# Reordering VectorE, SP and ScalarE work in the attention stage of a fused mLSTM and expert kernel

**Profiler page.** How to read it: one execution, slowest core, us unless ns; L and a number is a source line. 1 busy time by engine, 2 the same in 40 slices (tenths; PEclk the granted TensorE clock), 3 DMA queues, 4 the chain that set the end, 5 groups by cost and what they waited for, 6 DMA issues and landing times.

```text
span 417.5 us, 9563 instructions
## 1 busy us (share of the span) xinstructions
PE 386.8 (93%) x2749; PEld 359.5 (86%) x2750; DVE 274.2 (66%) x575; ACT 235.5 (56%) x443; POOL 193.8 (46%) x233
## 2 busy tenths in 40 slices
PE   4779979789999999999999999999999999999983
PEld 4768767679999999999999999988789898899773
DVE  6767473776766567777795698778637857325741
ACT  8666663655454565564455665466347956535840
POOL 7355254343555766624344347202634684622471
PEclk9599996699999999999999999999999999999998
DMA  8497885324433332225256555932516993831110
GB/s 233 151 273 226 278 229 161 110 64 142 125 90 95 94 90 71 73 71 170 63 160 199 170 135 172 323 133 57 187 43 222 344 370 125 312 111 35 29 36 14
DMA packets 33477, 62.46 MB, mean 150 GB/s; under 512 B 9166, under 2 KB 24017, under 8 KB 33314
## 3 DMA queue, kind: packets, MB, share of 16 engines
q1 hardware_dynamic: 31570, 56.58, 43.9%
q0 software_dynamic: 1808, 5.31, 4.0%
q10 hardware_dynamic: 64, 0.15, 0.1%
HBM read 55.17 MB, written 5.85 MB: 146 GB/s over the span
## 4 chain that ended last, share of the span: by engine, by line
PE 72%; DVE 4%; ACT 2%; issue 2%; POOL 1%; DVEq 0%; ACTq 0%; POOLq 0%
PE ps L1827 7%; PE ps L1829 7%; PE ps L1828 7%; PE ps L1791 5%; PE ps L1793 5%; PE ps L1792 5%; PE ps L2005 4%; PE ps L2007 4%; PE ps L2006 4%; PE ps L1938 3%; PE ps L1940 3%; PE ps L1939 3%; PE ps L1796 3%; PE ps L1795 3%; PE ps L1985 2%
## 5 line engine op out<-in xcount | busy, mean ns | idle before, releaser
L1000 ACT ACTIVATE soft<-ps 128x384 f32<-128x384 f32 x64 | 31.5, 492 | 68.7 <-PE ps L1796 66.8
L1318 DVE SCALAR_TENSOR_TENSOR gsum<-ps,soft 128x384 f32<-128x384 f32 x64 | 35.6, 557 | 43.4 <-ACT soft L1008 42.9
L748 POOL TENSOR_TENSOR win_lo<-win_raw,win_hi 128x256 fp32r<-128x256 f32 x32 | 24.3, 760 | 84.0 <-DVE win_hi L1303 83.0
L1827 PE MATMUL ps<-wout_hi,ghi 128*128 128x336 f32 x192 | 61.1, 318 | 0.0
L1829 PE MATMUL ps<-wout_hi,glo 128*128 128x336 f32 x192 | 60.7, 316 | 0.0
L1828 PE MATMUL ps<-wout_lo,ghi 128*128 128x336 f32 x192 | 60.7, 316 | 0.0
L1791 PE MATMUL ps<-xhi,win_hi 128*128 128x384 f32 x124 | 42.3, 341 | 1.6 <-DVE gsum L1318 1.2
L1793 PE MATMUL ps<-xhi,win_lo 128*128 128x384 f32 x124 | 41.9, 338 | 0.0
L1792 PE MATMUL ps<-xlo,win_hi 128*128 128x384 f32 x124 | 41.9, 338 | 0.0
L2005 PE MATMUL ps<-split,hthi 128*128 (+1 forms) x120 | 38.4, 320 | 2.7 <-DVE htlo L1490 2.7
L2007 PE MATMUL ps<-split,htlo 128*128 (+1 forms) x120 | 37.1, 309 | 0.0
(11 more groups left out here) (276 smaller groups left out, 999.3 us busy)
## 6 DMA issues: line engine op xcount, KB each, us to landing
e1raw<-w_e SPq DMA_DIRECT2D x24, 512.0 KB, 4.7
e2raw<-w_e SPq DMA_DIRECT2D x16, 640.0 KB, 5.6
win_raw<-w_in SPq DMA_DIRECT2D x32, 192.0 KB, 3.1
wout_raw<-w_out SPq DMA_DIRECT2D x32, 160.0 KB, 2.2
kq<-kq_t SPq DMA_DIRECT2D x16, 240.0 KB
wout_t<-w_out_t SPq DMA_DIRECT2D x2, 1536.0 KB, 9.9
kr<-k_rows SPq DMA_DIRECT2D x8, 240.0 KB, 6.3
vr<-v_rows SPq DMA_DIRECT2D x8, 240.0 KB, 7.1
```

Of the source, the lines that this page charges most:

```text
L1318: dve.scalar_tensor_tensor(half(gsum, hf), ps[:, hf, 0:S // 2], 0.0, half(soft, hf), ALU.max, ALU.add).then_inc(g_done, 1)
L1827: pe.matmul(o, ghi[u][:, cols], wout_hi[u][:, :], start=opens, stop=False, skip_group_check=True)
```

**Timings so far.**

| what | value |
|---|---|
| kernel before | 419.97 us, median of 3 runs (418.63 to 423.64) |
| profiled execution | 419.29 us, span 417.5 us |
| busy share of the span | PE 93%, VectorE 66%, ScalarE 56%, GpSimd 46% |
| granted clock of TensorE by slices of 10.4 us, in tenths, first ten | 9 5 9 9 9 9 6 6 9 9 |
| first product of the dense block (L1808) | at 89.39 us |
| one whole pass of a pair, L1665 to L1665 (38.17 to 45.23 us) | 7.06 us |
| VectorE 48x768 difference L1166, and L1168 of the same shape | 2.33 and 0.95 us |

**Computes.**

```python
for t in range(S):
    m_new = np.maximum(f_gate[:, :, t] + m, i_gate[:, :, t])
    f_stab = np.exp(f_gate[:, :, t] + m - m_new)
    i_stab = np.exp(i_gate[:, :, t] - m_new)
    m = m_new
    C = f_stab[:, :, None, None] * C + i_stab[:, :, None, None] * np.einsum('bhd,bhe->bhde', vt, kt)
    n = f_stab[:, :, None] * n + i_stab[:, :, None] * kt
    h_tilde = np.einsum('bhde,bhe->bhd', C, qt)
    nq = np.einsum('bhd,bhd->bh', n, qt)[:, :, None]
    y[:, :, t] = sigmoid(o_gate[:, :, t]) * h_tilde / np.maximum(np.abs(nq), 1.0)
...
x = moe(x)        # softplus(x @ w_in) @ w_out, 1536 tokens of 320
out = moe2(x)     # argmax routing to one of 8 experts, relu(x @ w1) @ w2, gated
```

**Patch.** Six things change together. On VectorE the state scan of a pair goes right behind its weigh, ahead of the clamp of the next pair but one and of the normaliser; for pair 0, queries and carries go ahead of weigh. On SP the row loads go ahead of the stores of a pair, store_pair(3) ahead of the first normaliser store, store_pair(4) ahead of the second, and the route columns of the first two tiles are loaded earlier, on the first half of the routing weights. TensorE runs 32 zero products instead of 16 at the start and 6 more behind turn_sums; the three casts of F for pair 1 stand together behind cast_d(0). The tail of D of pair 0 goes to bank 5 like that of the others. On GpSimd the input difference waits for gate_step 4 instead of 1. On ScalarE the exponential of d_row goes ahead of that of g_i.

```diff
--- before.py
+++ after.py
@@ -43,9 +43,8 @@
 EARLY = 6
 E1_PARTS, E2_PARTS = 16 * KT, 16 * 2
 CONSTS = 18
-WARM = 16
+WARM = 32
 ROUTE_AT = (3, 5)
-D_TAIL = lambda j: (5, 256) if j else (4, 0)
 ROUTE = F1 // 8
 
 
@@ -527,37 +526,38 @@
             load_kq(3)
             load_rows(3)
             load_kq(4)
+            load_rows(4)
             store_pair(0)
-            load_rows(4)
             load_kq(5)
             for u in range(2):
                 load_in(u, u)
                 load_out(u, u)
+            load_rows(5)
             store_pair(1)
             load_route_half(1)
-            load_rows(5)
             load_kq(6)
+            load_rows(6)
             store_pair(2)
-            load_rows(6)
             load_kq(7)
             sp.dma_start(og[1][:, :, :], o_t[1]).then_inc(og_second, 16)
-            store_normaliser(0, 0, EARLY, 1, rden_early)
             load_rows(7)
             store_pair(3)
+            store_normaliser(0, 0, EARLY, 1, rden_early)
+            sp.wait_ge(w_route_done, 1)
+            for u in range(2):
+                load_route(u, u)
             sp.wait_ge(rden_early, 16)
             for piece in spreads(0, EARLY):
                 spread(0, piece, rb_first if piece[0] == 0 else rb_early)
+            store_pair(4)
             store_normaliser(0, EARLY, H, 2, rden_stored)
-            store_pair(4)
             sp.wait_ge(rden_stored, 16)
             for piece in spreads(EARLY, H):
                 spread(0, piece, rb_loaded)
             store_pair(5)
-            sp.wait_ge(w_route_done, 2)
-            for u in range(2):
-                load_route(u, u)
             store_pair(6)
             store_pair(7)
+            sp.wait_ge(w_route_done, 2)
             tile_loads(0, 1)
             load_second()
             tile_loads(0, 2)
@@ -675,7 +675,7 @@
             pool.memset(f_keep[:, :].rearrange("p (c t) -> p c t", t=P)[:, :, 0], 0.0).then_inc(keep_done, 1)
             for parts in (f_parts, d_parts):
                 pool.memset(parts[:, :].bitcast(F32), 0.0).then_inc(const_pool, 1)
-            pool.wait_ge(gate_step, 1)
+            pool.wait_ge(gate_step, 4)
             pool.tensor_tensor(g_i[:, :], g_i[:, :], g_m[:, 1:S + 1], ALU.subtract).then_inc(input_step, 1)
             pool.memset(from_b[:, :], 0.0).then_inc(const_pool, 1)
             pool.memset(ones_b[:, :], 1.0).then_inc(const_pool, 1)
@@ -888,10 +888,10 @@
             for k in range(KT):
                 open_gate(0, k)
             act.preload_act_table_set("natural_log_exp_and_others")
+            act.wait_ge(gate_step, 5)
+            nc.scalar.activation(d_row[:, :], f_sum[:, :], ACT.Exp).then_inc(d_ready, 1)
             act.wait_ge(input_step, 1)
             nc.scalar.activation(g_i[:, :], g_i[:, :], ACT.Exp).then_inc(gate_exp, 1)
-            act.wait_ge(gate_step, 5)
-            nc.scalar.activation(d_row[:, :], f_sum[:, :], ACT.Exp).then_inc(d_ready, 1)
 
             def gate_column(j):
 
@@ -1194,8 +1194,7 @@
                     dve.wait_ge(carry_zeroed, 2)
                 ends = ps[:, 3, :].rearrange("p (c t) -> p c t", t=P)[:, 1:4, P - 1]
                 dve.tensor_copy(carry[u][:, :, 1:4], ends.unsqueeze(1).to_broadcast([P, V1, 3]))
-                last = ps[:, D_TAIL(j)[0], D_TAIL(j)[1] + P - 1:D_TAIL(j)[1] + P]
-                dve.tensor_copy(carry[u][:, :, 4], last.to_broadcast([P, V1])).then_inc(carry_done, 1)
+                dve.tensor_copy(carry[u][:, :, 4], ps[:, 5, 256 + P - 1:256 + P].to_broadcast([P, V1])).then_inc(carry_done, 1)
                 dve.wait_ge(qd_done, j + 1)
                 dve.wait_ge(carry_done, j + 1)
                 dve.sem_inc(d_read, 1)
@@ -1228,8 +1227,7 @@
                 if j >= 2:
                     dve.wait_ge(pv_done, j - 1)
                 dve.tensor_tensor(qd[u][:, P:FILL], kq[j % 3][:, 1, P:FILL], ps[:, 3, P:FILL], ALU.mult)
-                bank, at = D_TAIL(j)
-                dve.tensor_tensor(qd[u][:, FILL:S], kq[j % 3][:, 1, FILL:S], ps[:, bank, at:at + S - FILL], ALU.mult).then_inc(qd_done, 1)
+                dve.tensor_tensor(qd[u][:, FILL:S], kq[j % 3][:, 1, FILL:S], ps[:, 5, 256:256 + S - FILL], ALU.mult).then_inc(qd_done, 1)
 
             def normaliser(b, rows, pairs, before):
 
@@ -1278,22 +1276,23 @@
                 last.then_inc(cast_clamped, 1)
 
             clamp(0)
-            weigh(0)
             queries(0)
             carries(0)
+            weigh(0)
+            states(0)
+            clamp(1)
             for j in range(PAIRS - 1):
-                states(j)
-                if j == 0:
-                    clamp(1)
                 queries(j + 1)
                 carries(j + 1)
                 weigh(j + 1)
-                if j + 2 < PAIRS:
-                    clamp(j + 2)
+                states(j + 1)
                 if j == 4:
                     normaliser(0, slice(0, 16 * EARLY), (1, 2), 0)
                 if j == 5:
                     normaliser(0, slice(16 * EARLY, P), (3,), 1)
+                if j + 2 < PAIRS:
+                    clamp(j + 2)
+                if j == 5:
                     open_tile(0)
 
             def high_in(f, u, loaded):
@@ -1335,7 +1334,6 @@
                 high_out(2 * i + 1, 1, 32 * i + 32)
                 gate_tile(2 * i + 1, 1, read_1)
 
-            states(PAIRS - 1)
             open_tile(2)
             normalise(0)
             normalise(1)
@@ -1635,7 +1633,7 @@
                     elif k == 1:
                         pe.wait_ge(cast_clamped, 1)
                     else:
-                        pe.wait_ge(d_read, 1)
+                        pe.wait_ge(cast_read, cast_number(0, 1))
                 if j >= 2:
                     if k == 0:
                         pe.wait_ge(cast_clamped, j)
@@ -1653,7 +1651,7 @@
 
                 if j == 0:
                     pe.wait_ge(d_split, 1)
-                    pe.wait_ge(cast_read, cast_number(0, 1))
+                    pe.wait_ge(cast_read, cast_number(0, 0))
                 elif j == 1:
                     pe.wait_ge(d_read, 1)
                     pe.wait_ge(state_done, 1)
@@ -1661,9 +1659,8 @@
                     pe.wait_ge(cast_read, cast_number(j, 1))
                     pe.wait_ge(state_done, j)
                 d_pick = pick[:, :, :].rearrange("p n m -> p (n m)")[:, 2 * j * P + HALF:(2 * j + 1) * P + HALF]
-                bank, at = D_TAIL(j)
                 pe.matmul(ps[:, 3, P:FILL], d_pick, d_parts[:, P:FILL], start=True, stop=True)
-                pe.matmul(ps[:, bank, at:at + S - FILL], d_pick, d_parts[:, FILL:S], start=True, stop=True).then_inc(d_cast, 1)
+                pe.matmul(ps[:, 5, 256:256 + S - FILL], d_pick, d_parts[:, FILL:S], start=True, stop=True).then_inc(d_cast, 1)
 
             def score(j, h, c):
 
@@ -1692,7 +1689,7 @@
                 u = j % 2
                 if j >= 1:
                     pe.wait_ge(state_done, j)
-                    pe.wait_ge(d_read, j + 1)
+                pe.wait_ge(d_read, j + 1)
                 pe.wait_ge(v1_ready, j + 1)
                 pe.wait_ge(column_ready, j + 1)
                 for h in range(2):
@@ -1751,6 +1748,7 @@
             pe.wait_ge(const_pool, 3)
             keep_running(WARM, 5)
             turn_sums()
+            keep_running(6, 5)
             pe.wait_ge(pick_done, 1)
             pe.wait_ge(f_ready, 1)
             for k in range(KT):
@@ -1758,15 +1756,14 @@
             turn_gates()
             pe.wait_ge(f_col_done, 1)
             scores(0)
-            cast_f(1, 0)
             cast_d(0)
-            cast_f(1, 1)
+            for k in range(KT):
+                cast_f(1, k)
             updates(0)
             for j in range(PAIRS):
                 if j + 1 < PAIRS:
                     if j == 0:
                         scores(1)
-                        cast_f(1, 2)
                         cast_d(1)
                     else:
                         cast_d(j + 1)
```

**Predicted.** The prediction took TensorE, 93% busy, to bound the kernel almost everywhere, with gaps and a lost clock in the first stage's eight pairs. Gains of 2.2 + 4.8 + 5 + 3 = 15 us, less 3, gave 408 us, range 403.5 to 414.

**Outcome.** Run time went down by 1.6%.

The changed kernel takes 414.56 us (median of 20 runs, 411.25 to 420.06) where the kernel before took 419.77 us (20 runs). The ratio is 0.9835, with a 95% interval of 0.9805 to 0.9864: faster by 1.65%, about 7 us by the ratio and 5.2 us by the medians. The ratio is that of the fast runs alone (a run more than 1.5% above the fastest of its kernel is left out), the medians are those of all 20. The profiled execution took 414.33 us.

What follows compares the result with a forecast made beforehand.

Steps and rivals of the forecast that it cites:

- Plain passes: First stage, four passes: with the scan first, the product spreading D no longer waits 0.55 us for it; 2.2 us.
- Last passes: Last two first-stage passes: no waits on the scan, so TensorE's clock holds; 4.8 us of waiting, about 5 of slow products.
- The row loads ahead of the stores: Last two first-stage passes: GpSimd waited for row loads there, which now come ahead of the stores; no size of its own.
- The start, 3 us: Start: subtraction moved off a slow VectorE product (up to 1.4 us), more zero products for a fast clock; 3 us together.
- Three us off: Before the second stage: the normaliser's stores and spreads, issued one by one on SP, become the next limit; 3 us deducted.
- The stated way to a slower kernel: Start: 38 zero products stay at 0.30 us, delay first casts 2 us, gaps reopen; 422 us, slower by over 2% 0.02.

**Why the prediction was right in direction and too large in size.**

The prediction was 408 us, with a range of 403.5 to 414, and 0.81 for faster by over 2%. The kernel is faster, but by 1.65% (ratio 0.9835, interval 0.9805 to 0.9864), so the likeliest class, faster by over 2%, did not come, and the time lies at the range's upper edge: 414.56 us by the median, 413.0 by the ratio applied to the 419.97 us it was forecast from. The main cause of the gain is VectorE's order: the state scan of a pair ahead of the next clamp and of the normaliser. With that part alone the kernel fell from 421.6 to 414.44 us (ratio 0.978, interval 0.967 to 0.990), and the whole change without it took 420.76 us against 421.45 (ratio 0.998, interval 0.994 to 1.002).

The forecast was a sum of 2.2 + 4.8 + 5 + 3 - 3 = 12 us. In the two profiles its terms came out as follows.

- **Plain passes, four times 0.55 us: the spread of D no longer waits for the scan.** Right. From the spread of D of pair 2 to that of pair 5, three passes took 22.72 us before and 20.96 after, 1.76 us less. TensorE is busy in all 20.96 of them, and a plain pass is 6.47 us for 7.06. The fourth wait, ahead of pair 2, is gone too, but it lies in the stretch of the start below.
- **Last passes, 4.8 us of waiting and 5 us of slow products: "without the waits I expect the clock to hold".** This is the step that failed. From pair 5 to the dense block the kernel before took 35.55 us and the changed one 30.50, 5.05 us less instead of 9.8: 2.20 us less of idle time (3.64 for 5.84) and 2.85 us less of busy time (26.86 for 29.71), where 4.8 and 5 had been counted. The waits on the scan are gone (2.15 and 2.63 us), but VectorE now waits 2.17 and 3.03 us inside the two normalisers for den, the tile of the denominators, whose stores by SP land late; and the normalisers stand ahead of the clamp and of the reading of D. TensorE idles 0.37, 0.66 and later 1.38 us behind them, and the clock falls from 2.4 to 1.2 GHz again within both passes (0.85 and 0.86 of full speed on average, where 0.75 and 0.73 were before).
- **The row loads ahead of the stores, counted as a help against late rows in the last passes.** They helped pass 5 to 6: 6.98 us, where the changed kernel with SP's old order needed 9.58 and the kernel before with VectorE's new order alone 7.86. They did not help behind it, since what holds the rows of pair 7 and the den of pair 3 is a load of 1152 KB (og, the output gates) that is issued ahead of them. In the changed kernel it went out at 51.89 us and landed 14.1 us later. The table below has the first den store of pair 3 beside it (the second, which VectorE needs too, landed 2.4 us later in the changed kernel, at 68.5 us). In the six kernels with a change and with og issued ahead, den landed within 0.6 us of og, wherever its own issue stood; in the kernel before it was issued only 1.4 us ahead of og's landing, and VectorE never waited for it. With og moved behind it, it landed 6.6 us after its own issue instead of 11.7, and then VectorE's second wait was gone, GpSimd's idle time before v fell from 5.15 to 0.94 us and the last two passes took 8.30 and 10.77 us at a clock of 1.00, for 11.02 and 12.50. The timed runs of that kernel, 413.37 us beside 421.45 before (ratio 0.985), show no gain on the changed one, so what the late landing costs over many runs stays open. The changed kernel with SP's old order took 410.92 us beside 421.6 (ratio 0.978); its profile too has den in time and a clock of 1.00 in the last two passes, but its interval overlaps that of the changed kernel, so whether the new order on SP costs anything is open as well.

| kernel (one profile each) | og issued, landed (us) | den of pair 3 issued, landed (us) | pair 2 to the dense block (us) |
|---|---|---|---|
| before | 51.5, 65.2 | 63.8, 66.3 | 58.27 |
| changed | 51.9, 66.0 | 54.4, 66.1 | 51.46 |
| changed, SP as before | 49.8, 63.1 | 59.1, 63.3 | 49.35 |
| before, VectorE's loop changed alone | 54.1, 67.8 | 61.5, 67.2 | 51.06 |
| changed, start as before | 53.2, 68.3 | 56.1, 67.9 | 52.98 |
| changed, normalisers behind the clamp | 53.5, 67.0 | 56.1, 67.1 | 49.99 |
| changed, VectorE's loop as before | 54.4, 69.5 | 58.3, 69.7 | 58.14 |
| changed, og behind the stores | 61.9, 68.8 | 56.0, 62.6 | 47.01 |

- **The start, 3 us: GpSimd's subtraction moved off the slow VectorE product, and more zero products.** Wrong; nothing of it can be measured. The slow difference did fall from 2.33 to 0.95 us, but GpSimd's subtraction only moved beside two other VectorE instructions: it took 3.04 us where it had taken 1.54, the cast of F behind it 2.01 us where it had taken 0.55, and the first casts on TensorE began at 13.34 us for 13.40. After that, faster casts and scores and the first cast of pair 1, which no longer stands ahead of it, brought the spread of D of pair 0 forward by 2.3 us (16.84 for 19.15 us; the scores by 1.0). Then TensorE waited 1.24 us for the weighing, which now stands behind queries and carries, and the clock was at 0.70 from 20 to 31 us where it had been at 0.90. Pair 2 begins at 31.32 us for 31.12, although the wait of 0.55 us ahead of it is gone. With the whole start put back the kernel took 414.9 us (ratio 0.984, beside 0.9835 for the whole change).
- **Three us off, for the normaliser's chain as the next limit.** The direction was right and the size too large. The changed kernel reaches the dense block 6.61 us earlier and ends 5.1 us earlier. Of these 1.5 us, 0.9 are lost right behind its first products, which wait for the low parts of the normalised tile (0.43 us at 85.77 us); the first products behind the softplus come 5.73 us earlier, as the lines below show, before and after. The wait on the softplus itself has not grown. The other 0.6 us go in the 320 us that follow, and their cause stays open.

```profile
94.57 0.45 PE L1791 MATMUL ps<-xhi,win_hi 128*128 128x384 f32 x1 [1.18 <-DVE gsum L1318]
...
85.77 0.96 PE L1813 MATMUL ps<-xlo,win_hi 128*128 128x384 f32 x4 [0.43 <-DVE xlo L1261]
...
88.84 0.45 PE L1788 MATMUL ps<-xhi,win_hi 128*128 128x384 f32 x1 [1.19 <-DVE gsum L1317]
```


The account closes: -0.2 + 1.76 + 5.05 - 1.5 = 5.1 us, the difference of the two spans (417.5 and 412.4 us). Of the 6.9 us missing from the forecast 12, the last passes are 4.75, the start 3.2 and the plain passes 0.4, and the deduction of 3 us that came out as 1.5 gives 1.5 back. That the time lies at the range's edge and not further out is partly luck: the 3 us taken off for the normaliser's chain covered the 3 us of the start that did not come.

The stated way to a slower kernel, zero products that stay slow and hold back the first casts, did not come: the first 32 took 7.71 us, 0.24 each, and ended at 10.8 us.

On GpSimd and VectorE, the Trainium skill ("GPSIMD Engine Reference", section Specifications) says that GpSimd's SBUF interfaces are shared with VectorE, with contention for VectorE instructions in a 2-port mode or with two SBUF inputs. This case's traces agree for the difference, which has two SBUF inputs (2.33 us beside GpSimd, 0.95 without). The cast has one; it took 2.01 us for 0.55, and no run shows in which mode it ran. The scan of f_sum has two and took 1.75 us both beside the subtraction and without it, but the pair paid all the same: the scan began first (8.42 us), the subtraction 0.05 us behind it, and that took 3.04 us for 1.54. In the kernel before the subtraction began first (6.45 us), kept its 1.54, and VectorE's difference, 0.02 us behind it, was the long one. In each pair the one that began later took longer.

On the late den, the Trainium skill ("DMA: Bandwidth & Descriptors", section Queues, rings and completion order) says that each DMA engine consumes an issuer's descriptors in ring order, and that a later one may all the same finish its write before an earlier one. The trace of the changed kernel agrees with both: a store of 3 KB landed 11.7 us after its issue behind the 1152 KB load, and 2.6 us after it with nothing large ahead (at 72.32 us); but the rows of keys of pair 7, issued 1.7 us behind the load, landed 0.6 us ahead of it, and the rows of values, issued 0.5 us ahead of the store, 2.0 us behind it.

**What to carry to other kernels.**

Where one engine's product waits on a small instruction of another, look at what stands ahead of that instruction in program order: moving a 0.57 us scan ahead of a clamp and a normaliser that could wait took 7 us off, by the waits themselves and by the clock that TensorE lost behind them. When loads are moved ahead of stores on one issuing queue, check what large transfer the small store now follows, and who waits for it: here a 3 KB store landed with the megabyte issued before it. An instruction moved out of one collision must be checked for the next one; both halves of it are visible as rows whose mean differs from their twin's.

**What the runs showed of the hardware that was not expected.**

- TensorE's clock fell to 1.2 GHz after little idle time: in the changed kernel behind two waits of 0.37 and 0.66 us at 61.7 and 62.9 us, in otherwise fast work; the updates at 63.56 us were slow (1.31 us for 0.84). At 2.4 GHz a pass from pair 6 to 7 without a gap takes 8.04 to 8.12 us, and 11.02 with the clock lost within it, 1.19 us of that idle. Such waits do not always cost the clock: in the kernel before, two of 0.93 and 0.67 us came as close together, and the products behind them stayed fast (23 weighted values in 1.48 us, where the changed kernel, with its clock down, took 2.41 for the same 23 at 27.30 us).

```profile
25.13 0.50 PE L1649 MATMUL ps<-f_parts,pick 128*128 128x256 f32 x2 [0.93 <-DVE d_w L1276]
...
26.30 0.50 PE L1649 MATMUL ps<-f_parts,pick 128*128 128x256 f32 x2 [0.67 <-DVEq L1201]
...
27.41 1.48 PE L1720 MATMUL ps<-p_w,v 128*41 128x128 f32 x23
```

- The clock at the start differs from one execution to the next. The same 32 zero products were followed by scores of pair 0 in 1.61, 2.22, 2.57, 2.93 and 2.93 us in five profiles whose kernels are alike up to there, and pair 2 began between 30.14 and 32.99 us in those with the new loop. Single profiles of this kernel can't be compared by their end to better than about 3 us, which is why the passes were compared from pair 2 on.
- In the changed kernel the 16 DMA engines were nearly full from 52.28 to 59.26 us (a share of 0.98). The first den store of pair 3 was issued 4.6 us earlier there than in the same kernel with SP's old order, and landed 2.8 us later: its landing followed that of the large load ahead of it (66.0 and 63.1 us), not its own issue.
